# Attention and two feed-forward layers: v's first load behind q and k, and a new order of the work around the start

### What is the reference?

```python
# q, k, v: [1, 6016, 256]; w_in: [256, 2048]; w_out: [2048, 256]; all float32
qn = q / (norm(q, axis=1) + 1e-6)          # norms run over the 6016 tokens
kn = k / (norm(k, axis=1) + 1e-6)
s = kn.transpose(0, 2, 1) @ qn / tau       # 256 x 256
a = exp(s - s.max(-1)); a /= a.sum(-1) + 1e-9
x = v @ a                                  # [6016, 256]
h = x @ w_in1                              # first layer
g = (a0 + a1*h + a2*h**2 + a3*h**3) / (1 + |b0|*|h| + |b1|*h**2 + 1e-6)
y = g @ w_out1
h = y @ w_in2                              # second layer
out = (h * clip(h + 3, 0, 6) / 6) @ w_out2
```

### Which lines change?

The load of v's first block goes behind all loads of q and k; the transposes of it go to four loads before the end on TensorE, its rounding on ScalarE goes between the first quarter of w_out1 and the roots, and its low half on VectorE goes behind the reciprocals of the norms. The first six tiles of q and k are loaded one by one, where it was three, and ScalarE's queue issues four loads of k, where it was two. The norms stand one tile sooner among the products; the last two loads (three tiles) are multiplied half by half. Block 1's two transposes on VectorE go from ahead of step 0 into its slots 6 and 10. Two of w_in2's eight units are split ahead of step 0, where it was four, and the others in slots 7, 9, 22, 23, 25 and 26. The loads of w_in1 move forward.

```diff
@@ -56,21 +56,22 @@
     V_AT = 6, 10
 
 
-    V0_LOADED, V0_TRANSPOSED, V0_SPLIT = 7, 10, 14
-
-    COEF_SPREAD, COEF_USED = 6, 11
-
-
-    WU2_AHEAD = 4
-    WU2_AT = 7, 9, 23, 25
+    K_BY_ACT = 4
+
+    COEF_SPREAD, COEF_USED = 8, 13
+
+
+    WU2_AHEAD = 2
+    WU2_AT = 7, 9, 22, 23, 25, 26
     WD2_AT = 11, 13, 21, 24, 27, 29, 31, 33
     OUT_SLOT = SHIFT2 + LAG_DOWN2 - 1
     QK = 2
-    SINGLE = 3
+    SINGLE = 6
     loads = [(i, 1) for i in range(SINGLE)] + [(i, min(QK, TILES - i)) for i in range(SINGLE, TILES, QK)]
     NQK = 8
 
-    NORMS_BEHIND, SPREAD_BEHIND = len(loads) - 3, len(loads) - 2
+    V0_TRANSPOSED, NORMS_BEHIND, SPREAD_BEHIND = len(loads) - 4, len(loads) - 4, len(loads) - 3
+    BY_HALVES = 2
     LOWEST = -3.0e38
     EPS_NORM, EPS_SUM, Q_CONST = 1e-6, 1e-9, 1.0 + 1e-6
 
@@ -349,19 +350,18 @@
                     sp.wait_ge(qk_multiplied, n - NQK + 1)
                     sp.wait_ge(qk_squared, n - NQK + 1)
                 sp.dma_start(qk[:, n % NQK, 0, 0:m, :], q_h[:, i:i + m, :]).then_inc(qk_in[n % NQK], 16)
-                if n >= 2:
+                if n >= K_BY_ACT:
                     sp.dma_start(qk[:, n % NQK, 1, 0:m, :], k_h[:, i:i + m, :]).then_inc(qk_in[n % NQK], 16)
-                if n == V0_LOADED:
-                    m = tiles_of[0]
-                    sp.dma_start(v_tok[:, 0:m, :], tokens_of(v[0], 0, m).rearrange("(i p) c -> p i c", p=P))\
-                      .then_inc(v0_in, 16)
-            for part in range(4):
+            m = tiles_of[0]
+            sp.dma_start(v_tok[:, 0:m, :], tokens_of(v[0], 0, m).rearrange("(i p) c -> p i c", p=P)).then_inc(v0_in, 16)
+            load_wd1(0)
+            load_w1(0)
+            for part in range(1, 4):
                 load_wd1(part)
             load_wu2(0)
-            load_w1(0)
             load_wu2(1)
+            load_w1(1)
             load_v(1)
-            load_w1(1)
             load_wu2(2)
             load_wu2(3)
             for part in range(4):
@@ -518,7 +518,7 @@
                                         start=(n == 0 and i == 0),
                                         stop=(n == len(loads) - 1 and i == loads[n][1] - 1))
 
-            for n, (_, m) in enumerate(loads[:-1]):
+            for n, (_, m) in enumerate(loads[:-BY_HALVES]):
                 pe.wait_ge(qk_in[n % NQK], 32 * (n // NQK + 1))
                 for i in range(m):
                     for c in range(CT):
@@ -542,11 +542,12 @@
                     spread_inverse()
 
 
-            n = len(loads) - 1
-            pe.wait_ge(qk_in[n % NQK], 32 * (n // NQK + 1))
             for c in range(CT):
-                for i in range(loads[n][1]):
-                    done = qk_product(n, i, c)
+                for n in range(len(loads) - BY_HALVES, len(loads)):
+                    if c == 0:
+                        pe.wait_ge(qk_in[n % NQK], 32 * (n // NQK + 1))
+                    for i in range(loads[n][1]):
+                        done = qk_product(n, i, c)
                 done.then_inc(qk_half_made, 1)
             keep_clock(4)
 
@@ -732,7 +733,7 @@
         @block.scalar
         def _(act):
 
-            for n, (i, m) in enumerate(loads[:2]):
+            for n, (i, m) in enumerate(loads[:K_BY_ACT]):
                 act.dma_start(qk[:, n, 1, 0:m, :], k_h[:, i:i + m, :]).then_inc(qk_in[n], 16)
 
             def vT_split(blk, c, par):
@@ -767,21 +768,18 @@
                     nc.scalar.activation(absb[:], coef[:, 4:6], ACT.Abs).then_inc(absb_ready, 1)
                     act.wait_ge(absb_ready, 1)
                     nc.scalar.activation(root_b1, absb[:, 1:2], ACT.Sqrt).then_inc(absb_ready, 1)
-                if n == V0_SPLIT:
-                    w = width(0)
-                    for c in range(CT):
-                        act.wait_ge(vT_psum, c + 1)
-                        nc.scalar.activation(vT_hi[0][:, c, 0:w], H[:, c, 0:w], ACT.Copy).then_inc(vT_hi_done, 1)
-
-            for part in range(3):
-                wd1_round(part)
+
+            wd1_round(0)
+            w = width(0)
+            for c in range(CT):
+                act.wait_ge(vT_psum, c + 1)
+                nc.scalar.activation(vT_hi[0][:, c, 0:w], H[:, c, 0:w], ACT.Copy).then_inc(vT_hi_done, 1)
             act.wait_ge(norms_summed, 1)
             nc.scalar.activation(roots, sums, ACT.Sqrt).then_inc(roots_taken, 1)
 
             nc.scalar.activation(small[:, 41:42], ones[:, 0:1], ACT.Exp)
-            wd1_round(3)
-            wu2_round(0)
-            wu2_round(1)
+            wd1_round(1)
+            wd1_round(2)
 
             for c in range(CT):
                 act.wait_ge(logits_ready, c + 1)
@@ -796,12 +794,13 @@
 
 
             nc.scalar.activation(small[:, 40:41], ones[:, 0:1], ACT.Abs_reciprocal_sqrt)
-            wu2_round(2)
-            wu2_round(3)
+            wd1_round(3)
             act.wait_ge(sums_inverted, 1)
             act.wait_ge(first_made, CT + 1)
             nc.scalar.activation(wf_hi[:, 0, P:2 * P], first_folded(1, 0), ACT.Identity, scale=inverse_sum[:, 0:1])\
                .then_inc(first_hi, 1)
+            wu2_round(0)
+            wu2_round(1)
             act.wait_ge(root_b1_exact, 1)
 
             def q_terms(t, j):
@@ -941,15 +940,15 @@
                                         squares[:, n % 2, :, 0:m, :], ALU.add).then_inc(qk_summed, 1)
                 if n == COEF_USED + 1:
                     exact_root()
-                if n == V0_SPLIT:
-                    w = width(0)
-                    for c in range(CT):
-                        dve.wait_ge(vT_hi_done, c + 1)
-                        nc.vector.tensor_tensor(vT_lo[0][:, c, 0:w], H[:, c, 0:w], vT_hi[0][:, c, 0:w].bitcast(fp32),
-                                                ALU.subtract).then_inc(vT_lo_done, 1)
             dve.wait_ge(qk_summed, len(loads))
             nc.vector.tensor_tensor(square_sum[:, :, 0, :], square_sum[:, :, 0, :], square_sum[:, :, 1, :], ALU.add)\
               .then_inc(square_rows_summed, 1)
+
+            def v0_low(c):
+                w = width(0)
+                dve.wait_ge(vT_hi_done, c + 1)
+                nc.vector.tensor_tensor(vT_lo[0][:, c, 0:w], H[:, c, 0:w], vT_hi[0][:, c, 0:w].bitcast(fp32),
+                                        ALU.subtract).then_inc(vT_lo_done, 1)
 
 
             guard, by_k = small[:, 8:12], small[:, 30:32]
@@ -964,6 +963,7 @@
             nc.vector.reciprocal(inverse_q, norm[:, 0:2]).then_inc(inverse_ready, 1)
             link(nc.vector.tensor_scalar(norm_k, norm[:, 2:4], TAU, None, ALU.mult))
             link(nc.vector.reciprocal(by_k, norm_k))
+            v0_low(0)
 
             spread = probT[:, 0, :]
             dve.wait_ge(inverse_spread, 1)
@@ -975,6 +975,8 @@
                                                     ALU.mult, ALU.max, small[:, 42 + c:43 + c]))
                 nc.vector.tensor_scalar(small[:, 24 + c:25 + c], small[:, 42 + c:43 + c], -1.0, None, ALU.mult)\
                   .then_inc(logits_ready, 1)
+                if c == 0:
+                    v0_low(1)
 
             for c in range(CT):
                 dve.wait_ge(probT_psum, c + 1)
@@ -1005,13 +1007,10 @@
             nc.vector.scalar_tensor_tensor(wf_lo[:, 0, cols], first_folded(1, 0), inverse_sum[:, 0:1],
                                            wf_hi[:, 0, cols].bitcast(fp32), ALU.mult, ALU.subtract).then_inc(first_lo, 1)
 
-            v_transpose(1, 0, 1)
             dve.wait_ge(first_made, CT + 2)
             link(nc.vector.tensor_copy(wf_hi[:, 1, cols], first_folded(1, 1)))
             nc.vector.tensor_tensor(wf_lo[:, 1, cols], first_folded(1, 1), wf_hi[:, 1, cols].bitcast(fp32), ALU.subtract)\
               .then_inc(first_lo, 1)
-
-            v_transpose(1, 1, 1)
 
 
 
@@ -1113,7 +1112,7 @@
                         rest(0, at - LAG_REST_0)
                     if first and j - 1 in PIECE_AT[:-1]:
                         fold_split(PIECE_AT.index(j - 1) + 1)
-                    if j in V_AT and exists(t) and exists(t + 1) and not first:
+                    if j in V_AT and exists(t) and exists(t + 1):
                         v_transpose(t + 1, V_AT.index(j), 1 - par)
                     if j == LAG_DOWN1 and exists(t - 1) and slot(t, j) != J + LAG_DOWN1:
                         yT_split(t - 1)
```

### What did one profiled run look like?

How to read it: one execution, slowest core, us unless ns; L and a number is a source line. 1 busy time by engine, 2 the same in 40 slices (tenths; PEclk the granted TensorE clock), 3 DMA queues, 4 the chain that set the end, 5 groups by cost and what they waited for, 6 DMA issues and landing times.

```text
span 1105.1 us, 15700 instructions
## 1 busy us (share of the span) xinstructions
PE 1094.8 (99%) x4966; PEld 914.9 (83%) x4966; DVE 895.3 (81%) x1288; ACT 866.2 (78%) x1461; POOL 779.6 (71%) x624
## 2 busy tenths in 40 slices
PE   9999999999999999999999999999999999999998
PEld 8877688888888888888888888888888888888888
DVE  6799988888888888788788788788888888877742
ACT  6799888877877877777787787788777787777744
POOL 0469799777777777677677777777767767776653
PEclk9999999999999999999999999999999999999999
DMA  9950010010011011011011011001001001001010
GB/s 347 295 167 1 1 20 1 0 29 11 1 20 20 1 20 20 1 19 19 0 19 19 1 20 20 1 7 33 1 1 23 12 1 20 0 2 20 1 20 15
DMA packets 105472, 33.92 MB, mean 31 GB/s; under 512 B 92982, under 2 KB 98742, under 8 KB 105398
## 3 DMA queue, kind: packets, MB, share of 16 engines
q1 hardware_dynamic: 104960, 32.65, 11.9%
q10 hardware_dynamic: 438, 0.39, 0.1%
HBM read 26.87 MB, written 6.16 MB: 30 GB/s over the span
## 4 chain that ended last, share of the span: by engine, by line
PE 92%; DVE 5%; issue 1%; ACT 1%; DMA 0%; POOL 0%; SPq 0%; DVEq 0%; ACTq 0%
PE H L486 15%; PE H L488 15%; PE H L487 15%; PE OP L487 7%; PE OP L488 7%; PE OP L486 7%; PE YP L486 7%; PE YP L488 7%; PE YP L487 7%; PE OP L517 3%; DVE H L1030 1%; DVE T L1023 1%; DVE g_hi L1038 1%; DVE SQ L1045 1%; PE OP L686 1%
## 5 line engine op out<-in xcount | busy, mean ns | idle before, releaser
L431 POOL TENSOR_TENSOR SQ<-SQ,AB 128x512 f32<-128x512 f32 (+1 forms) x174 | 224.0, 1288 | 239.4 <-ACT SQ L820 239.4
L445 POOL TENSOR_TENSOR g_lo<-R,g_hi 128x512 fp32r<-128x512 f32 (+1 forms) x191 | 243.5, 1275 | 23.7 <-ACT g_hi L852 22.6
L437 POOL TENSOR_TENSOR g_lo<-SQ,Y 128x512 fp32r<-128x512 f32 (+1 forms) x192 | 247.7, 1290 | 12.7 <-DVE SQ L1073 12.6
L818 ACT ACTIVATE AB<-H,absb 128x512 f32<-128x512 f32 (+1 forms) x174 | 118.2, 680 | 138.2 <-PE H L488 138.1
L1023 DVE TENSOR_TENSOR T<-T,H 128x512 f32<-128x512 f32 (+1 forms) x192 | 128.9, 672 | 75.9 <-ACT T L826 75.5
L1038 DVE SCALAR_TENSOR_TENSOR g_hi<-H,coef,Y 128x512 fp32r<-128x512 f32 (+1 forms) x192 | 141.5, 737 | 60.0 <-ACT Y L839 59.4
L486 PE MATMUL H<-vT_hi,wf_hi 128*128 128x512 f32 (+1 forms) x384 | 149.3, 389 | 3.4 <-DVE wf_lo L989 1.8
L1079 DVE SCALAR_TENSOR_TENSOR R<-R,H 128x512 f32<-128x512 f32 (+1 forms) x192 | 128.1, 667 | 29.6 <-ACT R L845 28.1
L845 ACT ACTIVATE R<-H 128x512 f32<-128x512 f32 (+1 forms) x192 | 113.5, 591 | 48.0 <-PE H L488 48.0
L486 PE MATMUL YP<-g_hi,wd_hi 128*128 128x512 f32 (+1 forms) x384 | 149.3, 389 | 1.7 <-POOL g_lo L437 1.7
L1030 DVE SCALAR_TENSOR_TENSOR H<-T,coef,H 128x512 f32<-128x512 f32 (+1 forms) x192 | 143.0, 745 | 6.8
(11 more groups left out here) (124 smaller groups left out, 2075.3 us busy)
## 6 DMA issues: line engine op xcount, KB each, us to landing
qk<-in_q SPq DMA_DIRECT2D x22, 256.0 KB, 5.6
qk<-in_k SPq DMA_DIRECT2D x22, 256.0 KB, 6.2
out<-o_tok SPq DMA_DIRECT2D x88, 64.0 KB, 1.9
v_blocks<-in_v SPq DMA_DIRECT2D x80, 64.0 KB, 2.4
wd_raw<-in_moe_w_out SPq DMA_DIRECT2D x8, 512.0 KB, 9.6
wu_raw<-in_moe_w_in SPq DMA_DIRECT2D x4, 512.0 KB, 9.4
w_raw_a<-in_moe_w_in SPq DMA_DIRECT2D x2, 1024.0 KB, 7.9
v_blocks<-in_v SPq DMA_DIRECT2D x1, 512.0 KB, 7.0
```

The source lines that it names most:

```text
L431: nc.gpsimd.tensor_tensor(SQ[:, j % 4, 0:w], SQ[:, j % 4, 0:w], AB[:, j % 2, 0:w], ALU.add)\
L437: nc.gpsimd.tensor_tensor(g1_lo[:, j % 4, 0:w], SQ[:, j % 4, 0:w], Y[:, j % 2, 0:w], ALU.mult)\
L445: nc.gpsimd.tensor_tensor(g2_lo[:, j % 4, 0:w], R[:, j % 2, 0:w], g2_hi[:, j % 4, 0:w].bitcast(fp32), ALU.subtract).then_inc(g2_lo_done, 1)
```

### How fast was the old version?

| | |
|---|---|
| measured time, median of 3 | 1107.25 us |
| span of the profiled execution | 1105.1 us |
| TensorE (PE) busy | 1094.8 us, 99% |
| VectorE (DVE) busy | 895.3 us, 81% |
| ScalarE (ACT) busy | 866.2 us, 78% |
| GpSimd (POOL) busy | 779.6 us, 71% |
| the chain that ended last, by engine | PE 92%, DVE 5%, ACT 1%, issue 1% |
| mean of one 128x512 operation on GpSimd | 1.28 us |
| granted clock of TensorE in the 40 slices | 9 tenths or more in each |

### Faster or slower?

The edit hardly moved the run time (+0.47%).

The changed kernel took 1111.97 us, median of 5 runs (1110.84 to 1112.85), and the kernel before 1106.92 us (1106.51 to 1107.49): a ratio of 1.0047, with a 95% interval of 1.0034 to 1.0059. It is slower by 5 us, beyond the forecast range.

The account below looks back on a forecast made before the run. TensorE was taken to set the end until the logits, then VectorE to pace block 0. The terms, -1.5 + 0.3 - 0.3 + 1.3 + 0.4 = +0.2 us, were forecast as no change: 1107.4 us, between 1105.6 and 1109.0 us.

Parts of the forecast that it names:

- the 0.4 us for GpSimd's later splits of w_in2: Slots 22 and 26, GpSimd busy 14.00 of 14.00 us: two more splits of 1.28 us, with slack in front, lose 0.4 us.
- a way to 1111 us: Slower side: w_out1's quarter lands 2 us late, stalling TensorE as much; GpSimd's splits cost 2.5 us; slower by over 0.2%: 0.11.
- The early data: TensorE's first q-k products: six single tiles, and no load of v between them, give back about 1.5 us.
- The stall of the spread: Before the logits: ScalarE rounds late-landing w_out1 and splits v ahead of the roots, which the spread needs; 0.3 us lost.
- The transposes: VectorE: two transposes leave the place before step 0, 0.3 us gained; in its slots 6 and 10, 1.3 us lost.

### Why was the prediction wrong?

The forecast was no change, 1107.4 us in a range of 1105.6 to 1109.0 us; measured were 1111.97 us, 5.05 us more than before (ratio 1.0047, 1.0034 to 1.0059).

**The step that failed** is the 0.4 us for GpSimd's later splits of w_in2; they cost 3.0 us of waiting on TensorE and 0 to 2.9 us of lower clock behind it. The prediction saw that GpSimd is busy 14.00 of 14.00 us there, but priced the two moved units as 1.28 us of work each against a slack. It didn't ask when the kernel waits for the last unit. Before the change that unit ended at 160.9 us and TensorE asked for it at 166.26 us, a slack of 5.4 us. The change put it behind four more operations of GpSimd's slot 26, v's split among them (5.5 us), and behind two more units (2.5 us), and so it ended at 169.2 us, 8.3 us later. TensorE, whose queue is in order, stood idle for 2.86 us at the second layer's chunk 8. That idle stretch is the main cause: with the units' new places alone on the kernel before, the same wait of 2.86 us appeared and the kernel took 1110.64 us against 1106.71 us; with two units moved to slots 17 and 19 the changed kernel took 1107.25 us, without the wait. One slot later for the last unit made the wait 6.51 us and the time 1115.76 us. By the code the matmuls read that unit only from chunk 12 on; the wait at chunk 8 asks for all eight units, and no run here narrows it.

The prediction did name a way to 1111 us, near the measured time: the roots stall TensorE by 2 us, and the two splits cost their full 2.5 us of work. That the number is near is luck. The stall was about 0.2 us, and the splits cost a wait and a lower clock, not their work.

The Trainium skill, "PSUM — Partial Sum Buffer", in "Engine vs sequencer instructions", says that the queues of ScalarE, VectorE and GpSimd are strictly first in, first out; the trace of the changed kernel agrees for GpSimd, which began the split of v at 166.23 us, with TensorE idle from 166.5 us on, and the awaited unit only at 167.46 us.

**The clock was not thought of.** Behind the idle stretch TensorE ran at a granted clock of 0.50, the 1.2 GHz level: 14 matmuls, 2.86 us more, in the profiled execution of 1112.85 us; 7 matmuls, 1.5 us more, in another, of 1111.42 us; none in the profiled execution with the units' new places alone. Of the changed kernel's ten executions, eight had a mean clock of 0.997 or 0.998 and took 1111.42 to 1112.85 us, and two had 1.000 and took 1110.05 and 1110.84 us. With 6 extra matmuls in the wait, which left 1.48 us of it idle, the mean clock was 1.000 in all six executions, and the time was 1110.33 us against 1111.53 us for the changed kernel beside it, so the fall costs 1.2 us in the median and is spared when less of the wait is idle. By the Trainium skill, "TensorE: Matmul & The Clock Gate", in "Wait — 56ns, not 53.3ns?", back-to-back matmuls of 512 columns start 426.7 ns apart at the low clock and 215.7 ns apart at the high one; this trace agrees at the low clock with 0.43 us, and has 0.227 us at the high one, 5% more than the page.

**The early data, 1.5 us forecast: about 0.9 us.** The norms' matmuls came at 42.38 us instead of 44.17 us with one tile less in front of them (4 x 0.218 = 0.87 us), so 1.79 - 0.87 = 0.92 us were gained. The term was right in kind and too large. TensorE still waited for data: the first 12 tiles' 48 records took 11.53 us, where 0.218 us each would be 10.5 us.

**The stall of the spread, 0.3 us forecast: about 0.2 us**, the gain falling from 0.92 to 0.69 us at the end of the products. Here the forecast held.

**The transposes, a net 1.0 us forecast (1.3 us lost, 0.3 us gained): 0.5 to 0.7 us.** TensorE's lead of 0.67 us at slot 6 is 0.13 us at slot 19; with the transposes alone moved 0.72 us were lost. VectorE is full in step 0 as forecast (7.23 of 7.30 us); the size was under the forecast. Why not all of it arrives is open.

**What stays open.** The profiles show the start and step 0 as 0.13 us better on balance. But the kernel with units in slots 17 and 19 has a median 0.54 us above that of the kernel before (ratio 1.0006, 0.9997 to 1.0015), though in its profile block 2 begins within 0.02 us of it. The profiled execution of before was 0.33 us above its own median and that of this kernel 0.30 us below, so one pair of profiles can't settle tenths. More of them do show the start's gain: the filler matmuls behind the q-k products start at 48.26 to 48.72 us in seven of eight profiled executions with the new start, at 49.15 us in one, and at 49.09, 49.17 and 49.79 us in three with the old. Where the medians lose it again is open. Nor is it known why the clock fell for 14, 7 or 0 matmuls after the same idle time. One more cost is seen: with the units in slots 22 to 25, so that nothing waits for the last, 1108.63 us were measured, 1.4 us more than with slots 17 and 19; there GpSimd's late sums hold up ScalarE by up to 2.1 us, and the chain reaches TensorE.

### What carries over to other kernels?

When work that is needed once is moved later in a full queue, its price is not its duration. Look up which wait its result must meet, when it ended before, and add to that end every operation that the queue now takes in front of it; if the sum passes that wait, the whole excess is lost at once, on the engine that sets the end. A full engine is safest given extra work where it still waits for others, as GpSimd did in slots 17 and 19, and an idle stretch on TensorE can cost more than its length: here 2.86 us of it were followed by up to 2.86 us lost to the lower clock. Look too whether the wait asks for more than the next operation reads.

### What was not expected of the hardware?

After idle stretches of 2.86 and 2.87 us the granted clock of TensorE fell to 0.50 for 14, 7 or 0 matmuls of 512 columns, from one execution to the next. After 6.51 us it fell too, and 8 matmuls ran slowly, fewer than the 14 after 2.86 us. With the idle part cut to 1.48 us it stayed at 1.00, in six executions of six.

In step 1 a slot with four GpSimd operations took three of about 1.25 us and one of 1.71 us (starts at 151.03, 152.74, 153.99, 155.24 and 156.49 us in the changed kernel), 5.46 us in all, as long as TensorE's slot of 87.04 / 16 = 5.44 us: there was no room to catch up.
